# Bucketed attention: a head's values weighed whole in the next head's slots, in two column groups

**Trace summary.** How to read it: one execution, slowest core, us unless ns; L and a number is a source line. 1 busy time by engine, 2 the same in 40 slices (tenths; PEclk the granted TensorE clock), 3 DMA queues, 4 the chain that set the end, 5 groups by cost and what they waited for, 6 DMA issues and landing times.

```text
span 565.9 us, 8762 instructions
## 1 busy us (share of the span) xinstructions
PE 506.3 (89%) x3378; PEld 411.0 (73%) x3378; DVE 312.7 (55%) x500; ACT 303.1 (54%) x449; POOL 126.9 (22%) x83
## 2 busy tenths in 40 slices
PE   4599999999999999999996776677698889998996
PEld 3489999999999999999993222123387668886874
DVE  4244555545555454555535311016999897888850
ACT  2367667676666767666655100002744775676650
POOL 3130303003030210300000000005333455454641
PEclk9999999999999999999999796789999999999999
DMA  8897373596645972371009499992000020001001
GB/s 195 183 189 165 68 171 64 111 344 146 151 85 129 329 159 67 76 199 67 1 10 395 190 379 393 377 378 107 1 2 0 0 75 0 1 0 74 0 0 74
DMA packets 49333, 75.76 MB, mean 134 GB/s; under 512 B 24752, under 2 KB 27696, under 8 KB 48688
## 3 DMA queue, kind: packets, MB, share of 16 engines
q1 hardware_dynamic: 48792, 73.85, 44.2%
q10 hardware_dynamic: 504, 1.39, 1.1%
HBM read 51.45 MB, written 3.15 MB: 96 GB/s over the span
## 4 chain that ended last, share of the span: by engine, by line
PE 76%; DMA 7%; DVE 7%; issue 3%; SPq 2%; ACT 2%; POOL 1%; DVEq 0%; POOLq 0%
PE o_acc L288 32%; PE unit L288 30%; PE unit L894 11%; DMA w<-in_moe_w 6%; DVE fu L795 2%; DVE g L806 1%; PE o_acc L860 1%; DVE fe L790 1%; SPq L325 1%; PE unit L950 1%; POOL g_lo L506 1%; ACT fe L612 1%; DMA turned<-in_q 1%; DMA vn<-in_v 1%; DVE fv L798 1%
## 5 line engine op out<-in xcount | busy, mean ns | idle before, releaser
L675 DVE TENSOR_REDUCE nmax<-unit 128x1 f32<-128x768 f32 x96 | 91.9, 957 | 123.5 <-PE unit L288 123.5
L541 ACT ACTIVATE probs<-unit,shift,keep 128x768 f32<-128x768 f32 x96 | 95.3, 993 | 94.1 <-DVE shift L678 94.1
L288 PEld LDWEIGHTS o_acc<-vn,turned 128*128 128x128 f32 x1152 | 136.5, 191 | 4.8 <-issue 0.5
L288 PE MATMUL o_acc<-vn,turned 128*128 128x64 f32 x1152 | 138.7, 270 | 0.3 <-DMA vn<-in_v 0.3
L288 PE MATMUL unit<-op 128*128 128x512 f32 (+1 forms) x384 | 93.1, 366 | 6.1 <-DMA op<-bit 6.1
L506 POOL TENSOR_TENSOR g_lo<-g,g_hi 128x1024 fp32r<-128x1024 f32 x24 | 73.0, 3040 | 88.3 <-ACT g_hi L619 88.3
L894 PE MATMUL unit<-ident,probs 128*128 128x128 f32 x576 | 80.6, 277 | 1.3 <-ACT probs L541 1.3
L549 ACT COPY turned<-unit 128x768 f32<-128x768 f32 x96 | 75.7, 788 | 1.3 <-PE unit L894 1.2
L288 PEld LDWEIGHTS unit<-op 128*128 128x128 f32 x384 | 60.2, 195 | 15.2 <-issue 10.8
L894 PEld LDWEIGHTS unit<-ident,probs 128*128 128x128 f32 x576 | 68.0, 152 | 1.9 <-issue 1.8
L288 PE MATMUL unit<-wo_hi,g_hi 128*128 128x512 f32 x96 | 38.9, 405 | 12.4 <-DVE m_pack L784 5.5
(11 more groups left out here) (120 smaller groups left out, 585.3 us busy)
## 6 DMA issues: line engine op xcount, KB each, us to landing
w<-in_moe_w SPq DMA_DIRECT2D x16, 2048.0 KB, 11.8
op<-cuts SPq DMA_DIRECT2D x31, 384.0 KB
op<-cuts SPq DMA_DIRECT2D x31, 192.0 KB
w_in_sb<-in_moe_w_in SPq DMA_DIRECT2D x1, 4096.0 KB, 19.6
wo_raw<-in_moe_w_out SPq DMA_DIRECT2D x2, 2048.0 KB, 17.0
vn<-in_v SPq DMA_DIRECT2D x8, 384.0 KB, 3.4
out_x<-stage SPq DMA_DIRECT2D x12, 256.0 KB, 2.4
qn<-in_q SPq DMA_DIRECT2D x14, 192.0 KB, 4.3
```

The source lines that it names most:

```text
L288: return nc.tensor.matmul(out_, lhsT, rhs, start=start, stop=stop, skip_group_check=True)
L541: sc.activation(probs[i % 3][:, :], unit("S", i)[:, 0:S], ACT.Exp, bias=shift[:, g % 4, t:t + 1], scale=keep[:, g % 4, t:t + 1], accum_out ...
L675: ve.tensor_reduce(nm, unit("S", i)[:, 0:S], AX.X, ALU.max, negate=True).then_inc(max_done, 1)
```

**Old kernel.**

- median of 3 runs: 570.3 us (566.44 to 573.83)
- the profiled execution: its time: 567.69 us
- its span, first to last instruction: 565.9 us
- TensorE busy: 506.3 us (89%)
- VectorE, ScalarE busy: 312.7 us (55%), 303.1 us (54%)
- mean granted TensorE clock: 0.972

**Task.**

```python
q_bits = (np.einsum('bhsd,dk->bhsk', q, proj) > 0)      # k alike; 6 bits make a bucket
mask = q_bucket[:, :, :, None] == k_bucket[:, :, None, :]
scores = scale * np.matmul(q, k.transpose(0, 1, 3, 2))
scores = np.where(mask, scores, -1e9)
attn = softmax(scores)                                   # (exp(scores - max)) / (sum + 1e-9)
out = np.matmul(attn, v)                                 # (2, 8, 768, 64)
...
logits = x @ phi; slot_input = softmax_0(logits).T @ x   # 8 experts with 4 slots each, w1, relu, w2
x = softmax_1(logits) @ slot_out
h = x @ w_in; out = (h * tanh(softplus(h))) @ w_out
```

**Modification.**

- **Weighing is turned round.** `weigh(g, k)` takes the values of key tile k (128x64) as the stationary operand and moves the turned probabilities of all 768 query rows past them, as two halves of 384 columns. The two halves write partitions 0 to 63 and 64 to 127 of the bank, so they stand in two column groups of the array. Six calls, k = 0 to 5, sum up a whole head. They run one in a slot of the next head (`weigh(h - 1, s)`), so `turned` now holds whole heads (two places of 128 x 6 x 768).
- **The result is transposed**, so it is turned back: ACT copies the bank to `ot` (`copy_out`, in slot 0 of the head after), TensorE does three transposes (`turn_out`, side piece "F" in slot 1 of heads 2 to 15), and `norm` follows there, one head later than before.
- **The order in a slot** is turn_probs, side piece, weighing, scores(i + 2). Weighing stood last before.
- **After the last slot** stand turn_out(14), the six weighings of head 15, and its turn_out.
- **Room:** for the larger `turned`, one of the two places of qn and kn serves every pair but pair 1, so the loads of pair n wait until pair n - 1 is turned; `rows_const`, qn1 and kn1 lie in the weights' ring, `cuts` lies elsewhere, and SP waits for the last two heads' operands before `load_w1(2)`.
- Side pieces of head h use `o_bank(h)` instead of `o_bank(h + 1)`.

```diff
     def side_piece(h, s):
         pair = h // 2 + 1 if h % 2 == 0 else (h + 3) // 2
+        if s == 1 and h >= 2:
+            return "F", h - 2
...
             def load_qk(n):
-                b = n % 2
+                b = qk_place(n)
                 if n >= 2:
-                    sp.wait_ge(t_done, t_pieces(n - 2, 1))
+                    sp.wait_ge(t_done, t_pieces(n - 1 if n > 2 else 0, 1))
...
+            for g in (G - 2, G - 1):
+                done, count = ops_of(g)
+                sp.wait_ge(done, count)
             load_w1(2)
...
             def copy_probs(i):
+                g, t = i // T, i % T
                 act.wait_ge(p_turned, i + 1)
-                if i >= 3:
-                    act.wait_ge(pv_done, i - 2)
-                sc.copy(turned[i % 3][:, :, :].rearrange("p k q -> p (k q)"), unit("P", i)[:, 0:S]).then_inc(p_by_act, 1)
+                if g >= 2:
+                    act.wait_ge(pv_done, g - 1)
+                sc.copy(turned[g % 2][:, :, t * P:(t + 1) * P], unit("P", i)[:, 0:S].rearrange("p (k q) -> p k q", q=P)
+                        ).then_inc(p_by_act, 1)
+
+            def copy_out(g):
+                act.wait_ge(pv_done, g + 1)
+                if g >= 1:
+                    act.wait_ge(o_turned, g)
+                sc.copy(ot[:, :], o_bank(g)[:, 0:HS]).then_inc(o_copied, 1)
...
+                if s == 0 and h >= 2:
+                    copy_out(h - 2)
                 copy_probs(i)
...
-                dve.wait_ge(pv_done, T * (g + 1))
+                dve.wait_ge(o_turned, g + 1)
...
-            def weigh(i):
-                g, t = i // T, i % T
-                pe.wait_ge(p_by_act, i + 1)
...
-                for k in range(T):
-                    ins = mm(o_bank(g)[:, D * t:D * t + D], turned[i % 3][:, k, :], vn[g // 2 % 2][:, g % 2, k, :],
-                             k == 0, k == T - 1)
-                ins.then_inc(pv_done, 1)
+            def weigh(g, k):
+                if k == 0:
+                    pe.wait_ge(p_by_act, T * (g + 1))
+                    if g >= 2:
+                        pe.wait_ge(normed, g - 1)
...
+                    for piece in [side_piece(g, s) for s in range(T)]:
+                        if piece and piece[0] == "T":
+                            pe.wait_ge(t_copied, piece[1] + 1)
...
+                for e in range(2):
+                    ins = mm(o_bank(g)[D * e:D * e + D, 0:HS], vn[g // 2 % 2][:, g % 2, k, :],
+                             turned[g % 2][:, k, HS * e:HS * (e + 1)], k == 0, k == T - 1)
+                if k == T - 1:
+                    ins.then_inc(pv_done, 1)
+
+            def turn_out(g):
+                pe.wait_ge(o_copied, g + 1)
+                for t in range(3):
+                    f = slice(t * P, (t + 1) * P)
+                    ins = nc.tensor.transpose(o_bank(g)[:, f], ot[:, f], ident[:, :])
+                ins.then_inc(o_turned, 1)
...
+                if piece and piece[0] == "F":
+                    turn_out(piece[1])
+                if h >= 1:
+                    weigh(h - 1, s)
                 if i + LEAD < T * G:
                     scores(i + LEAD)
-                if i >= 1:
-                    weigh(i - 1)
-            weigh(T * G - 1)
+            turn_out(G - 2)
+            for k in range(T):
+                weigh(G - 1, k)
+            turn_out(G - 1)
```

More of the change, by code:

```diff
@@ L111, in build_program @@
         att_at = top[0]
-        qn = [sb(f"qn{n}", [P, T, 2, D]) for n in range(2)]
-        kn = [sb(f"kn{n}", [P, T, 2, D]) for n in range(2)]
+        W1, SLOT = 4 * C * F, 4 * (C * F + FC * DM)
+        ring_at = (nc.sbuf_usable_end - 2 * SLOT) // 32 * 32
+        early_at = [ring_at]
+        rows_const = sb("rows_const", [P, 4, S], at=early_at)
+        qn = [sb(f"qn{n}", [P, T, 2, D], at=early_at if n else None) for n in range(2)]
+        kn = [sb(f"kn{n}", [P, T, 2, D], at=early_at if n else None) for n in range(2)]
         qk_t = sb("qk_t", [P, 2, S])
+        cuts = sb("cuts", [P, 4, S], F32R)
         QA, QB, KA, KB = range(4)
@@ L123, in build_program @@
         probs = [sb(f"probs{n}", [P, S], at=e_at if n < 2 else None) for n in range(3)]
-        turned = [sb(f"turned{n}", [P, T, P]) for n in range(3)]
-        first_qk = [t[:, :, :].rearrange("p k q -> p (k q)").rearrange("p (h t d) -> p h t d", h=2, t=T)
-                    for t in turned[0:2]]
+        turned = [sb(f"turned{n}", [P, T, S]) for n in range(2)]
+        first_qk = [t[:, 0, :].rearrange("p (h t d) -> p h t d", h=2, t=T) for t in turned]
+        ot = sb("ot", [P, HS])
         hash_w = sb("hash_w", [P, 32])
@@ L255, in rest_bank, with qk_place, qk_loads @@
         def rest_bank(h):
-            return o_bank(h + 1)
+            return o_bank(h)
+        def qk_place(n):
+            return 1 if n == 1 else 0
+        def qk_loads(n):
+            return 1 if n == 1 else n - 1
         def ops_of(g):
@@ L572, in _ @@
                     exponentials(i + LEAD)
+            copy_out(G - 2)
+            copy_out(G - 1)
             for n in range(0, NT, 2):
@@ L707, in _ @@
                     bits(piece[1], rest_bank(h))
+                if piece and piece[0] == "F":
+                    norm(piece[1])
                 if T * h + s + LEAD < T * G:
                     row_max(T * h + s + LEAD)
-                if s == 0 and h > 0:
-                    norm(h - 1)
+            norm(G - 2)
             norm(G - 1)
@@ L895, in turn_probs @@
                 ins.then_inc(p_turned, 1)
-            def weigh(i):
-                g, t = i // T, i % T
-                pe.wait_ge(p_by_act, i + 1)
[L901 to L910, removed]
-                for k in range(T):
-                    ins = mm(o_bank(g)[:, D * t:D * t + D], turned[i % 3][:, k, :], vn[g // 2 % 2][:, g % 2, k, :],
-                             k == 0, k == T - 1)
-                ins.then_inc(pv_done, 1)
+            def weigh(g, k):
[3 more added lines that the diff above has]
+                        pe.wait_ge(normed, g - 1)
+                    if g % 2 == 0:
+                        pe.wait_ge(v_in[g // 2 % 2], 16 * (g // 4 + 1))
+                    for piece in [side_piece(g, s) for s in range(T)]:
+                        if piece and piece[0] == "T":
+                            pe.wait_ge(t_copied, piece[1] + 1)
+                        if piece and piece[0] == "H":
+                            pe.wait_ge(bits_done, piece[1] + 1)
+                for e in range(2):
[9 more added lines that the diff above has]
+                ins.then_inc(o_turned, 1)
             pe.wait_ge(consts, 1)
@@ L932, in _ @@
                 if piece and piece[0] == "H":
-                    if h > 0:
-                        pe.wait_ge(normed, h)
+                    if h >= 2:
+                        pe.wait_ge(normed, h - 1)
                     hashes(piece[1], rest_bank(h))
+                if piece and piece[0] == "F":
+                    turn_out(piece[1])
+                if h >= 1:
+                    weigh(h - 1, s)
                 if i + LEAD < T * G:
                     scores(i + LEAD)
-                if i >= 1:
-                    weigh(i - 1)
-            weigh(T * G - 1)
+            turn_out(G - 2)
+            for k in range(T):
+                weigh(G - 1, k)
+            turn_out(G - 1)
             def x_tile(n, c):
```

27 lines of the change are left out of this document (13 added, 14 removed).

**Predicted.** TensorE's order set the pitch before; afterwards the wait for the exponential would. Gains 6.5 + 1.2 + 3.8 less 4.5 give 7.0 us, 567.7 to 560.7 profiled, plus 0.46%: 563 us median, range 550 to 584.

**Effect.** The changed kernel takes 563.7 us (median of 7 runs, 560.82 to 565.6) against 568.94 for the kernel before (7 runs). The ratio is 0.99, 95% interval 0.9857 to 0.9943: a small gain, under 2%. The profiled execution took 563.15 us.

What follows compares the result with a forecast made beforehand.

Steps and rivals of the forecast that it cites:

- Two groups side by side, 0.64 of streaming and 0.35 for the grouping: One weighing on TensorE: 0.99 us, made of 0.64 streaming and 0.35 for entering and leaving column groups.
- In turn: Rival: a weighing's two column groups stream one after another, 1.63 us each; 608 us, or near 580 with three rounds; chance 0.14.
- no change of grouping paid: Rival: weighing costs only its streaming, 0.64 us; 549 us, or 556 with half the grouping cost paid; chance 0.13.
- The chain takes the place of the work removed: Plain slots: TensorE's wait for the exponential sets the pace; a pair lasts 5.05 us instead of 5.30, not 4.72.
- the chain: From a tile's scores through maximum and exponential to its turnings two slots later: at least 3.51 us.
- The chain doesn't bind: Rival: a step is shorter in a full pipeline, so TensorE's 2.36 us sets the slot; 15 us more gain, 548 us; chance 0.07.
- Hashes and halves: Side work in heads 1 to 12: even heads 16.2 us, odd 16.8, two heads 33.0 instead of 34.08; gain 6.5.
- Head 0: First head, which has no weighing: head 1 starts at 38.4 instead of 42.24; gain 3.8 us.
- Heads 13 to 15: Heads without halves or hashes: 15.5 us each instead of 15.9; gain 1.2 us.
- The tail: End of attention, last turnings to next stage: 8.6 us instead of 4.10; loss 4.5 us.
- Covers: Late loads and copies cost nothing; bit rows have 17 us of slack, of which the change takes some 9.
- waits or half clock: Rival: new waits for operands, or the clock lost for one head, costing some 14 us; 577 us; chance 0.08.

Runs made afterwards that it cites:

- e8: e1 with only the first half of each head's queries (384 of 768) weighed, in one column group; 540.98 us, ratio 0.9497.
- e5: Changed kernel with scores ahead of weighing and two key tiles weighed together in every odd slot, none in even slots; 535.84 us, ratio 0.9368.
- e10: e5 with the transposes of head 14's result between the second and third weighing of head 15; 535.56 us, ratio 0.9396.
- e1: Changed kernel with scores ahead of weighing again in each slot, nothing else different; 542.17 us, ratio 0.9531.
- e2: Kernel before the change with each row maximum taken twice; 569.32 us, ratio 1.0022.
- e3: Changed kernel with each row maximum taken twice; 603.97 us, ratio 1.0605.
- e4: Changed kernel with ScalarE's copy of a turned half ahead of its copy of the turned probabilities in the same slot; 558.86 us, ratio 0.9834.
- e7: e5 with three key tiles weighed together in slots 2 and 5 only, instead of two in every odd slot; 563.17 us, ratio 0.9866.
- e9: e5 with e4's order on ScalarE and all six weighings of head 15 ahead of the transposes of head 14's result; 535.59 us, ratio 0.9373.

**Why the prediction was right.**

The forecast was 563 us, measured were 563.7. The mechanism came out; that the two agree to 0.7 us is in part luck. The forecast took 7.0 us off the profiled execution (567.69 to 560.7) and then added 0.46% for the median. Measured on the profiled executions, 4.5 us went (567.69 to 563.15), and the changed kernel's median is only 0.1% above its profiled time. The gain between the medians is 5.2 us. A gain forecast 2.5 us too large thus met an addition of 2.3 us of which only 0.55 was there. By the forecast's own steps:

- **Two groups side by side, 0.64 of streaming and 0.35 for the grouping.** A slot without a wait takes 2.35 or 2.39 (turnings 0.74, or 0.78 where they had to wait), forecast 2.36. e8 shows that the second group is free, and the blocks of e5 and e10 that a round streams 0.32. *In turn* is out; so is *no change of grouping paid*: what is paid is 0.35 to 0.39 in this order and 0.30 in e1's.
- **The chain takes the place of the work removed.** The pair is 5.11, forecast 5.05: 3.52 for the chain (3.51) and scores 1.58 into the slot whose turnings waited (1.54). e1, e2 and e3 show that this wait is the cause. *The chain doesn't bind* is out. The wait in a plain pair is 0.37 (5.11 less 2.35 and 2.39), forecast 0.33, an estimated 17 us in 45 pairs against the 15 of this rival. The 19.7 us that e1 saved from head 1 on also hold its cheaper grouping.
- **Hashes and halves.** Even heads 16.4 (154.25 to 170.64, the turnings of heads 8 and 9) against 16.2, odd ones 16.7 (137.58 to 154.25) against 16.8; two heads 33.06 against 33.0. Gain of heads 1 to 12: 6.3, forecast 6.5. I had taken 0.70 for the hash block ahead of a weighing; it takes 0.78.
- **Head 0:** head 1 begins at 38.54, forecast 38.4. Gain 3.7. Both profiled executions have the slow first turnings (1.51), so the comparison is fair; with the faster start of e1 it would have been 1.25 us more.
- **Heads 13 to 15: the term that was mis-sized.** Forecast gain 1.2, measured 0.1: from head 13's first turnings to the last of head 15, 44.2 us (236.74 to 280.96) against 44.3 (246.72 to 291.02). I took all 18 slots as plain. The last but one has no scores. Before, that made it 1.95 instead of 2.65 (289.07 to 291.02); now its chain stays as long, TensorE idles 1.11 us, and it lasts 2.73 (278.23 to 280.96).
- **The tail:** 8.57, forecast 8.6, loss 4.5. But the forecast's terms add up to 8.85, not to 8.6. By parts: to the first `turn_out` 2.22 (forecast 2.29), its transposes 0.48 (0.33), six weighings and the second copy 4.67 (4.99), the rest 1.20 (1.24). So the close agreement of the whole owes something to a slip in the sum; added up rightly, the forecast was some 6.75 us of gain instead of 7.0.
- Sum on the trace: 6.3 + 3.7 + 0.1 - 4.5 = 5.6, which is 295.12 - 289.53. The rest of the program took 0.8 us more (561.1 - 289.53 = 271.6 against 565.9 - 295.12 = 270.8); no run settles why, and other runs of the same code behind attention lie between 269.7 (e8) and 274.9 (e10).
- **Covers:** no wait for operands appeared behind the first scores of attention. The bit rows of head 8 are issued from 129.48 to 132.41, for scores that start at 150.40 (slot 4 of head 7): 18.0 us ahead. Before it was 17.9 (138.70 for 156.64). The issues moved forward with TensorE, and the 9 us of slack that the forecast gave away were not taken. The clock row shows 9 from slice 3 on to the end of attention, so *waits or half clock* is out. The 5 in its second slice lies in head 0 and before; the row of the kernel before shows 9 there, but its turnings are as slow (1.51), so nothing was lost by the change.

The Trainium skill, "TensorEngine Tiling (Array Packing)", has the two rules that the prediction set against each other: section Performance Considerations offers the swap of operands with twofold column tiling for 64 moving columns, and section Tiling Modes says that a change of tiling mode drains TensorE. The trace agrees with the first: four matmuls in two groups take as long as two in one (e8). It agrees with the second as far as 0.30 to 0.39 us go at each change, half as often in e5; that a drain takes them, no run shows.

**What to carry to other kernels.**

Before work is taken from the busiest engine, add up the chain from what it produces to what it consumes again, and compare it with the slots in between: work that lies between the two is cover, and removing it, or moving it ahead of the producer or behind the consumer, exposes the chain. Here a change that saves 0.26 us of TensorE's work a slot was worth 1%, and with two lines exchanged 4.7%. A doubled link of the chain, run in both kernels, tells slack from none. Changes of column grouping have a price of their own, so products in groups are best put together, as long as the stretches without them still cover the chain.

**What the hardware showed unexpectedly.**

- A hash block of 32-column groups directly ahead of a weighing of 64-column groups saves nothing: 0.78 and 0.80, as if each stood alone (for 0.64 of streaming).
- The cost of grouping depends on the neighbour: turnings, weighing, scores, turnings 2.35 to 2.39; turnings, scores, weighing, turnings 2.30.
- Two groups of 64 stationary float32 columns with different moving data run at the speed of one (0.87 for four matmuls, 0.86 for two).
- TensorE starts head 0 fast in some executions and slowly in others, whatever the version: the first six turnings take 1.51 us in the changed kernel, e4, e7, e8 and e9, with head 0 at 14.6, and 0.85 in e1, e5 and e10, with head 0 at 13.3. Ahead of them TensorE streams eight matmuls of scores in 2.90 us and idles 1.3 us for the exponential in all of these. A difference of 1.3 us between two traces can be this alone; no run settles what decides it.
- The granted clock doesn't always tell of it. From 22 to 28 us it is 0.50 in the changed kernel (one half, the lower level) and 0.97 in e1, but 1.00 in e4 and in the kernel before, whose first turnings take 1.51 all the same. The lengths of like rows are the safer sign.
